# The first product's copy on DVE and every rest on Pool, in a kernel of linear attention and two MLPs

## The diff under test

The copy of the first product moves from ACT to DVE. The rests of g, and those of the first block's x, move from DVE to Pool, which makes the others already. Pool's subtractions are cut into pieces of 512 columns or fewer. On Pool and ACT the splits of weights and x around them change places: Pool makes the sums of weight blocks first, then the rests of g, and the rests of weights after them.

```diff
@@ Pool
             def blocks_rest(u):
                 n = prepared_up(u)
                 pool.wait_ge(up_hi, 2 * n + 1)
-                nc.gpsimd.tensor_tensor(up_w[u % 3][:, 1, 0:3, :], a_raw[:, n % 2, 0:3, :],
-                                        up_w[u % 3][:, 0, 0:3, :].bitcast(F32), ALU.subtract).then_inc(up_lo, 1)
+                for at in (slice(0, 2), slice(2, 3)):
+                    r = nc.gpsimd.tensor_tensor(up_w[u % 3][:, 1, at, :], a_raw[:, n % 2, at, :],
+                                                up_w[u % 3][:, 0, at, :].bitcast(F32), ALU.subtract)
+                r.then_inc(up_lo, 1)
...
+            def g_rest(q, j):
+                u = units_of(q)[-1]
+                at = (2, 3, 0, 1)[j]
+                pool.wait_ge(g_hi, 2 * q + j // 2 + 1)
+                nc.gpsimd.tensor_tensor(g_split[:, q % 2, 1, at, :], hid[:, u % 4, at, :],
+                                        g_split[:, q % 2, 0, at, :].bitcast(F32), ALU.subtract).then_inc(g_lo, 1)
...
                 pool.wait_ge(x_hi, OPS * blk + i + 1)
-                nc.gpsimd.tensor_tensor(x_ops[:, i, 1], src, x_ops[:, i, 0].bitcast(F32),
-                                        ALU.subtract).then_inc(x_lo, 1)
+                for k in range(2):
+                    r = nc.gpsimd.tensor_tensor(x_ops[:, i, 1, k], src[:, k], x_ops[:, i, 0, k].bitcast(F32),
+                                                ALU.subtract)
+                r.then_inc(x_lo, 1)
...
             for kind, n, q in steps():
                 blk, p, pairs = block_of(q)
                 if kind == "up":
+                    ends = n == last_unit(blk) and blk + 1 < 2 * NB
+                    if n + 3 < US and prepared_up(n + 3) is not None:
+                        block_sums(prepared_up(n + 3))
+                    if ends:
+                        for i in range(3):
+                            x_rest(blk + 1, i)
+                    if n == units_of(q)[-1]:
+                        for j in range(4):
+                            g_rest(q, j)
+                    if ends:
+                        for i in range(3, OPS):
+                            x_rest(blk + 1, i)
+                    if n == 0:
+                        dn_rest(1)
+                        divide(UNITS - 1, 1, BATCHES - 1, 1)
                     if n == U2 + 1:
                         dn_rest(Q2 + 1)
-                    if n + 3 < US and prepared_up(n + 3) is not None:
-                        block_sums(prepared_up(n + 3))
-                    if n == last_unit(blk) and blk + 1 < 2 * NB:
-                        for i in range(OPS):
-                            x_rest(blk + 1, i)
                     if n + 3 < US and prepared_up(n + 3) is not None:
                         blocks_rest(n + 3)
                         sums_rest(n + 3)
...
@@ ACT
-            def copy_s1(u):
-                hid_free(u)
-                act.wait_ge(prod_done, OPS * u + 1)
-                nc.scalar.copy(hid[:, u % 4, 3, :], bank_a[u % 2]).then_inc(s1_copied, 1)
...
                 if kind == "up":
-                    copy_s1(n)
                     if ends:
...
                     if n == 0:
-                        sums_top(2)
                         dn_top(1)
...
@@ DVE
+            def copy_first(u):
...
+                dve.wait_ge(prod_done, OPS * u + 1)
+                nc.vector.tensor_copy(hid[:, u % 4, 3, :], bank_a[u % 2]).then_inc(s1_copied, 1)
...
-            def g_rest(q, j):
-                u = units_of(q)[-1]
-                at = (2, 3, 0, 1)[j]
-                dve.wait_ge(g_hi, 2 * q + j // 2 + 1)
-                nc.vector.tensor_tensor(g_split[:, q % 2, 1, at, :], hid[:, u % 4, at, :],
-                                        g_split[:, q % 2, 0, at, :].bitcast(F32), ALU.subtract).then_inc(g_lo, 1)
...
                     first = n == units_of(q)[0]
+                    copy_first(n)
                     for i in range(5):
                         combine(n, i)
-                        if p == 1 and first and i < 4:
-                            g_rest(q - 1, i)
...
                     for i in range(results):
                         sum_up(q, i)
-                        if splits and results - 6 <= i < results - 2:
-                            g_rest(q + 1, i - results + 6)
```

More of the change, by code:

```diff
@@ L157, in linear_attention_then_two_mlps @@
         dn_landed = [sem(f"dn_landed{i}") for i in range(2)]
-        diff_set, x_hi, x0_lo, x_lo = sem("diff_set"), sem("x_hi"), sem("x0_lo"), sem("x_lo")
+        diff_set, x_hi, x_lo = sem("diff_set"), sem("x_hi"), sem("x_lo")
         prod_done, s1_copied, sum_set = sem("prod_done"), sem("s1_copied"), sem("sum_set")
@@ L304, in sums_rest @@
                 pool.wait_ge(up_hi, 2 * n + 2)
-                nc.gpsimd.tensor_tensor(up_w[u % 3][:, 1, 3:7, :], s_raw[:],
-                                        up_w[u % 3][:, 0, 3:7, :].bitcast(F32), ALU.subtract).then_inc(up_lo, 1)
+                for at in (slice(0, 2), slice(2, 4)):
+                    to = slice(at.start + 3, at.stop + 3)
+                    r = nc.gpsimd.tensor_tensor(up_w[u % 3][:, 1, to, :], s_raw[:, at, :],
+                                                up_w[u % 3][:, 0, to, :].bitcast(F32), ALU.subtract)
+                r.then_inc(up_lo, 1)
             def dn_rest(q):
@@ L310, in dn_rest @@
                 pool.wait_ge(dn_hi, n + 1)
-                nc.gpsimd.tensor_tensor(dn_w[:, q % 2, 1], d_raw[:], dn_w[:, q % 2, 0].bitcast(F32),
-                                        ALU.subtract).then_inc(dn_lo, 1)
+                for c in range(2):
+                    r = nc.gpsimd.tensor_tensor(dn_w[:, q % 2, 1, c], d_raw[:, c], dn_w[:, q % 2, 0, c].bitcast(F32),
+                                                ALU.subtract)
+                r.then_inc(dn_lo, 1)
+            def g_rest(q, j):
[4 more added lines that the diff above has]
+                                        g_split[:, q % 2, 0, at, :].bitcast(F32), ALU.subtract).then_inc(g_lo, 1)
             def x_rest(blk, i):
@@ L334, in _ @@
             sums_rest(0)
+            block_sums(1)
+            blocks_rest(1)
             with pool.Fori(0, BATCHES - 1) as b:
@@ L337, in _ @@
                 unit(lambda keys, m: rest(keys, 2 * b + 3, m), lambda g: divide(2 * b + 1, g, b, 1))
-            block_sums(1)
             divide(UNITS - 2, 0, BATCHES - 1, 0)
-            blocks_rest(1)
             sums_rest(1)
+            for i in range(3):
+                x_rest(0, i)
             divide(UNITS - 2, 1, BATCHES - 1, 0)
             block_sums(2)
+            for i in range(3, OPS):
+                x_rest(0, i)
             pool.wait_ge(kv_done, 2 * UNITS)
             blocks_rest(2)
+            sums_rest(2)
             dn_rest(0)
-            sums_rest(2)
             divide(UNITS - 1, 0, BATCHES - 1, 1)
-            dn_rest(1)
-            divide(UNITS - 1, 1, BATCHES - 1, 1)
             for kind, n, q in steps():
@@ L612, in up @@
                     if u == units_of(q)[0] and p == 0:
[L613 to L616, removed]
+                        pe.wait_ge(x_lo, OPS * blk + i + 1)
                     if i == 0 and u >= 2:
@@ L795, in _ @@
             sums_top(0)
+            blocks_top(1)
             with act.Fori(0, BATCHES - 1) as b:
@@ L802, in prepare_x @@
             def prepare_x(keys, m):
-                if keys and m == 1:
-                    blocks_top(1)
+                if keys and m == 0:
+                    sums_top(1)
                 if keys and m == 2:
@@ L810, in prepare_x, with prepare_ops @@
                     x_top(0, 0)
-                if not keys and m == 0:
-                    sums_top(1)
                 if not keys and m == 1:
+                    x_top(0, 1)
+            def prepare_ops(j):
+                if j == 1:
                     x_top(0, 2)
[L816 to L821, removed]
+                if j == 2:
                     act.wait_ge(q_lo, CUTS * UNITS)
                     act.wait_ge(proj_done, 2 * KB * UNITS)
-                    x_top(0, 4)
+                    x_top(0, 3)
             unit(UNITS - 1, 1, lambda h: copy_num(UNITS - 2, h), prepare_ops, prepare_x)
             copy_num(UNITS - 1, 1)
+            x_top(0, 4)
+            copy_num(UNITS - 1, 2)
             x_top(0, 5)
-            copy_num(UNITS - 1, 2)
             x_top(0, 6)
@@ L834, in _ @@
             blocks_top(2)
+            sums_top(2)
             dn_top(0)
[L837 to L844, removed]
-            def copy_s1(u):
-                hid_free(u)
-                act.wait_ge(prod_done, OPS * u + 1)
-                nc.scalar.copy(hid[:, u % 4, 3, :], bank_a[u % 2]).then_inc(s1_copied, 1)
             def relu_rest(u):
@@ L982, in differ @@
                 t = blk % NB
-                if i == 0 and k == 0 and blk >= 2:
-                    dve.wait_ge(x_lo, OPS * (blk - 1))
+                if i == 0 and k == 0 and blk >= 1:
+                    dve.wait_ge(x_lo, OPS * blk)
```

(19 more changed lines are left out.)

## The computation

```python
def _attn_ref(q, k, v, w_phi):                    # 4 batches, 8 heads, 576 rows, 64 wide, 128 features
    def phi(x):
        proj = np.einsum('bhsd,df->bhsf', x, w_phi)
        proj = proj - np.max(np.abs(proj), axis=-1, keepdims=True)
        return np.concatenate([np.exp(proj), np.exp(-proj)], axis=-1)
    q_p, k_p = (phi(q), phi(k))
    kv = np.einsum('bhsf,bhsd->bhfd', k_p, v)
    z = np.sum(k_p, axis=2)
    num = np.einsum('bhsf,bhfd->bhsd', q_p, kv)
    den = np.einsum('bhsf,bhf->bhs', q_p, z)[..., None] + 1e-06
    return num / den

x = attention output as (2304, 512)
r = np.maximum(x @ w_in, 0.0)                     # w_in 512 x 2048
x = (r * r) @ w_out                               # w_out 2048 x 512
gate = 1.0 / (1.0 + np.exp(-(x @ w_gate)))        # w_gate, w_val 512 x 1536
out = (gate * (x @ w_val)) @ w_out2               # 1536 x 512
```

## The kernel as it stood

| | before |
|---|---|
| median time | 1066.91 us |
| the profiled execution's own time | 1071.57 us |
| its span in the profile | 1069.7 us |
| PE busy | 1010.2 us (94%) |
| DVE busy | 684.5 us (64%) |
| ACT busy | 437.0 us (41%) |
| Pool busy | 322.9 us (30%) |
| mean granted TensorE clock | 0.98 |

### Profiler output for the unedited kernel

One profiled execution on the slowest core, in us unless ns is written; L12 is line 12 of the kernel. 1 busy time (PEld: TensorE's weight loads), 2 busy tenths in 40 slices (PEclk: granted clock), 3 DMA queues, 4 the chain that ended last, 5 costly groups with the idle time before them and its releaser, 6 DMA issues.

```text
span 1069.7 us, 15652 instructions
## 1 busy us (share of the span) xinstructions
PE 1010.2 (94%) x5856; PEld 961.9 (90%) x5856; DVE 684.5 (64%) x1074; ACT 437.0 (41%) x710; POOL 322.9 (30%) x246
## 2 busy tenths in 40 slices
PE   7999999849999899998999996999999999999998
PEld 6999999839999899998999986888898999889997
DVE  5687888947666555665656754666756556665555
ACT  5777777743554332353333533333312112221111
POOL 4433333565633200023002576775320001300000
PEclk9999999979999999999999998999999999999999
DMA  6322224255586444554443535676566465674621
GB/s 194 90 67 66 66 66 133 89 184 231 195 324 235 173 166 175 192 201 149 178 181 111 220 148 237 251 270 254 229 218 234 177 222 202 212 264 183 216 108 60
DMA packets 45215, 191.77 MB, mean 179 GB/s; under 512 B 22240, under 2 KB 24288, under 8 KB 32096
## 3 DMA queue, kind: packets, MB, share of 16 engines
q1 hardware_dynamic: 45008, 190.72, 49.7%
q10 hardware_dynamic: 144, 0.20, 0.1%
HBM read 134.81 MB, written 56.10 MB: 178 GB/s over the span
## 4 chain that ended last, share of the span: by engine, by line
PE 80%; DVE 8%; issue 6%; ACT 3%; POOL 2%; SPq 0%; ACTq 0%; DVEq 0%; DMA 0%; POOLq 0%
PE y_ps L653 16%; PE ab_ps L632 14%; PE bd_ps L632 13%; PE y_ps L657 11%; PE d_ps L632 5%; PE a_ps L632 5%; PE num_ps L554 5%; PE proj_ps L505 5%; PE kv_ps L524 5%; DVE g_split L1054 2%; DVE x L1070 1%; PE q_tr_ps L536 1%; DVE x_diff L998 1%; DVE hid L1076 1%; ACT g_split L879 1%
## 5 line engine op out<-in xcount | busy, mean ns | idle before, releaser
L653 PE MATMUL y_ps<-g_split,dn_w 128*128 128x384 f32 x1152 | 205.2, 335 | 5.3 <-DVE x L1070 3.7
L653 PEld LDWEIGHTS y_ps<-g_split,dn_w 128*128 128x128 f32 x1152 | 199.6, 188 | 8.3 <-issue 4.1
L1070 DVE TENSOR_TENSOR x<-y_ps,x 128x384 f32<-128x384 f32 (+1 forms) x258 | 154.4, 601 | 54.8 <-PE y_ps L653 37.1
L632 PE MATMUL ab_ps<-x_ops,up_w 128*128 128x384 f32 x900 | 173.9, 338 | 11.7 <-ACT hid L849 11.0
L632 PE MATMUL bd_ps<-x_ops,up_w 128*128 128x384 f32 x900 | 170.5, 341 | 2.7 <-DVE hid L1048 2.7
L632 PEld LDWEIGHTS ab_ps<-x_ops,up_w 128*128 128x128 f32 x900 | 159.3, 190 | 14.7 <-ACT hid L849 11.3
L1048 DVE TENSOR_TENSOR hid<-bd_ps,hid 128x384 f32<-128x384 f32 x150 | 82.9, 557 | 139.9 <-PE bd_ps L632 77.1
L632 PEld LDWEIGHTS bd_ps<-x_ops,up_w 128*128 128x128 f32 x900 | 161.6, 193 | 3.3 <-DVE hid L1048 3.3
L657 PE MATMUL y_ps<-dn_w,g_split 128*128 128x512 f32 x648 | 158.0, 397 | 1.7 <-DVE x L1070 1.3
L657 PEld LDWEIGHTS y_ps<-dn_w,g_split 128*128 128x128 f32 x648 | 118.5, 188 | 37.3 <-DVE x L1070 11.9
L1054 DVE TENSOR_TENSOR g_split<-hid,g_split 128x384 fp32r<-128x384 f32 x168 | 119.5, 711 | 5.5 <-ACT g_split L879 5.5
(11 more groups left out here) (68 smaller groups left out, 1224.5 us busy)
## 6 DMA issues: line engine op xcount, KB each, us to landing
up_w<-up_kept SPq DMA_DIRECT2D x40, 1792.0 KB, 7.4
up_kept<-up_w SPq DMA_DIRECT2D x20, 1792.0 KB, 8.4
dn_w<-dn_kept SPq DMA_DIRECT2D x28, 1024.0 KB, 4.8
dn_kept<-dn_w SPq DMA_DIRECT2D x14, 1024.0 KB, 8.6
d_raw<-w_out SPq DMA_DIRECT2D x14, 512.0 KB, 6.4
q_in<-q_t SPq DMA_DIRECT2D x8, 576.0 KB, 4.0
out<-x SPq DMA_DIRECT2D x18, 256.0 KB, 6.1
v_one<-v_n SPq DMA_DIRECT2D x32, 128.0 KB, 3.5
```

The source lines that it names most:

```text
L632: mm = nc.tensor.matmul(bank[u % 2], up_w[u % 3][:, wp, a, k * P:(k + 1) * P], x_ops[:, i, xp, k, :], start=i < 3 and k == 0 and m == 0, s ...
L653: mm = nc.tensor.matmul(y_ps[:, o % 2, 0:HALF], dn_w[:, q % 2, wp, c, n % KC * P:(n % KC + 1) * P], g, start=c == 0 and m == 0, stop=c == ...
L1070: nc.vector.tensor_tensor(to, of, to, ALU.add).then_inc(y_summed, 1)
```

## Measured

Change in run time: -3.3%.

| | before | after |
|---|---|---|
| median time | 1066.91 us | 1032.05 us (1031.5 to 1032.85) |
| ratio to before, 95% interval | | 0.9673 [0.9656, 0.969] |
| the profiled execution's own time | 1071.57 us | 1032.85 us |
| its span in the profile | 1069.7 us | 1031.1 us |
| PE busy | 1010.2 us | 1001.4 us |

The changed kernel is 34.9 us faster. Of the 38.6 us between the two spans, 29.8 are idle time of PE (1069.7 - 1010.2 = 59.5 before, 1031.1 - 1001.4 = 29.7 after), and 8.8 are busy time: the same 5856 matmuls took less. The profiled execution before was itself 4.7 us above the median and the one after 0.8 us, so up to about 4 of the 38.6 us belong to that one execution.

What follows compares the result with a forecast made beforehand. The prediction took PE to bound the kernel, busy 1010.2 of 1069.7 us. About 40 us removed and 4 us given back made 1066.9 - 40 + 4 = 1031 us, with a range of 1021 to 1046 us.

Steps and rivals of the forecast that it cites:

- Where the kernel is bound, and what held it: Whole kernel: PE bounds it; 34.7 of its 59.5 us idle are the fourth product's waits for ACT's late copy.
- On DVE the copy has no weights ahead of it, so nearly all of the 34.7 us should go.: Fourth product's waits for the copy: moved from ACT to DVE, it removes nearly all of 34.7 us.
- "Aftermath" of the gaps: Matmuls behind the two long gaps: their slowness (six take 2.29 us instead of 1.20) goes too, about 5 us.
- Pool's load: 168 rests on Pool, about 1.0 us each, add some 170 us; 13 to 15 us per first-MLP pair fits PE's 15.6.
- The rival: Down in 42 pairs: Pool's stretched pieces cost about 1 us each, time ends near 1072 us; chance of slower 0.07.
- Given back at block starts and ends, 3 to 5 us.: Block starts and ends: rests of g due about 7 us later, their chain as long; 3 to 5 us lost.

## Looking back

### Why the prediction was right in its sum and incomplete in its mechanism

The prediction was 1031 us (range 1021 to 1046), the kernel took 1032.05, 34.9 us less than 1066.91. The main cause is waiting in line: PE's fourth product of a unit stood waiting for ACT's copy of the first one out of its bank, and the copy stood behind other work in ACT's list, at the two longest waits behind a split of weights that waited for Pool. PE's waits for the copy fell from 34.7 to 7.0 us. But it takes two edits to have the gain. With the copy alone moved to DVE the kernel took 1051.96 us (16.7 us gained, beside 1068.63), with everything else and the copy left on ACT 1060.34 us (8.3 gained), with both 34.9. Putting ACT's splits later in its own list, with nothing moved between engines, gave 1052.66 us, so most of what the copy's move brings comes from its place in the list and not from the engine.

**Where the kernel is bound, and what held it.** The prediction said that PE is the bound and that 34.7 us of its idle time is waiting for the copy, late because ACT stands in a split that waits for Pool's sums. The bound and the 34.7 us were right: this waiting fell to 7.0 us (3 waits of 4.6 us together and 2 of 2.4 us). The reason holds for the two long ones of the twelve waits, 14.75 and 8.29 us. The second of them before the change, ACT and PE:

```profile
652.65 1.04 ACT L762 CAST up_w<-s_raw 128x1024 fp32r<-128x1024 f32 x1 [4.56 <-POOL s_raw L294]
...
654.13 4.21 PE L632 MATMUL ab_ps<-x_ops,up_w 128*128 128x384 f32 x12 [8.29 <-ACT hid L849]
```

The other ten, 11.7 us together, had the copy behind ACT's relu, squares, tops of g and splits that waited for nothing.

**"On DVE the copy has no weights ahead of it, so nearly all of the 34.7 us should go."** This is the step that failed, as an account of the gain. The wait did go from the copy, but ACT was still late, and the relu and the top of g stood behind the same wait. With the copy alone moved, DVE stood at a rest of g with the sums of y behind it, and PE waited 5.3 and 5.6 us at the first downs of the two MLPs instead. The prediction didn't ask what else stood behind ACT's wait. The gain came out as forecast because the change also cuts and reorders Pool's work, with the sums of weight blocks first: with the rests of g (g minus its top, which is its fp32r copy) left on DVE and everything else changed, the kernel took 1033.60 us. So far as the prediction gave these parts no us of their own, its number was met by luck. Of the 18.4 us between 1051.96 and 1033.60 us, two parts were tried alone, both with the rests of g on Pool: the cut is worth about 5 us and a part of the order about 6 (below). The remainder, with the new places of the first block's x rests and of the splits in attention, no run took apart.

**"Aftermath" of the gaps, estimated at 5 us.** The mechanism was right, and so was the size for the two gaps that it priced: the matmuls of the two units behind them were busy 10.4 and 9.9 us before and 7.8 and 7.7 after, 4.8 us less together. PE's busy time as a whole fell by 8.8 us, of which a part may belong to the one execution profiled before. What the term left out are slow matmuls behind shorter waits: behind a wait of 2.6 us the clock was 0.70 from 376 to 381 us, and that unit's matmuls went from 9.3 to 7.5 us. The granted clock before was 0.60 in the long gap (226 to 240 us) and 0.50, the lower of its two levels, in the 3 us behind it; again 0.50 from 654 to 658 us. After the change the lower level is still to be seen behind the remaining gap, 0.50 from 238 to 243 us, where the down's matmuls took 2.3 us more than before.

**Pool's load.** A piece of 384 columns was estimated at 1.0 us and 170 us in all; measured 1024 ns and 166.4 us. The reckoned 13 to 15 us of Pool in a pair of the first MLP were up to 15.5 of 15.6 us (264.7 to 280.3 us), in which PE had no gap, so it fitted as narrowly as was said. Behind the first down PE waited for no rest of g by more than 0.4 us. The rival, that Pool would make down wait by 1 us in each pair and end the kernel near 1072 us, didn't come about.

**Given back at block starts and ends, 3 to 5 us.** One wait of 4.5 us is there, but for another reason: at the first down Pool begins the rests of g at 234.15 us, behind a divide and the sums, though ACT had the tops ready at 229.55. It was the length of Pool's list and not that of the chain of relu and squares; where that chain stands alone, at the starts of the next two blocks, the wait was 0.4 us. At two block ends PE waits 2.5 and 1.8 us for the copy on DVE, where it had waited 2.1 and 0.7 us for another addition of DVE before, so those give back about 1.5 us.

**What the prediction left out.** Two parts of the change that it gave no us turned out to carry more than the move of the rests of g. Cutting Pool's subtractions to 512 columns is worth about 5 us (uncut 1037.66 us, ratio 0.9715 [0.9699, 0.9732] against 0.9673 [0.9656, 0.969]). Putting a rest of weights and a divide back ahead of Pool's sums costs about 6 us (1038.97 us, ratios 0.9726 and 0.9673), nearly all at the start of the first MLP, where PE waited 12.58 us instead of 4.50. Moving the 168 rests of g from DVE to Pool, which the prediction priced most carefully, changed nothing that the whole time shows (1033.60 us with them on DVE, ratios 0.9678 and 0.9673). In one trace of each kernel it costs 2.1 us at the start of the first MLP and saves 5.2 in the first block of the second and 1.6 behind it, 3.9 us over both MLPs, while attention, whose code is the same, ended 3.2 us later; what it is worth stays open.

On the cut, the Trainium skill's page "SBUF — State Buffer", section "Who interferes with whom", says that a DVE instruction with two SBUF inputs contends with a GpSimd instruction that reads SBUF, and one with at most one SBUF input (outside DVE's two-port modes) doesn't. The traces agree: DVE's difference of x, both inputs in SBUF, averaged 1172 and 1071 ns in the kernel with Pool's operations uncut and 905 and 926 ns with them cut, while its sum of a PSUM bank and an SBUF tile of the same size took 558 ns in spite of Pool's 512 us of work. Uncut, PE waited 5.2 us for sums of y that stood behind such differences.

### What to carry to other kernels

When PE waits for a short operation, find what that operation's engine waited for in the step before, and then list everything that stands behind that wait: moving the one victim that the profile names frees PE only until the next victim. The order inside an engine's list (here Pool's sums first, ACT's splits behind the copy) was worth as much here as moving the work to another engine (16.0 us with ACT's splits later, 16.7 with the copy on DVE), and can be tried first, since it moves no work. Where DVE works with two SBUF inputs beside Pool, keep Pool's operations short.

### What the hardware showed beyond what was expected

A DVE operation with two SBUF inputs can, by its timeline, wait out more than one Pool operation. With the rests of g back on DVE, one of 384 columns, 0.55 us when undisturbed, took 4.10 us. From the timelines of that kernel, DVE and then Pool:

```profile
226.49 4.10 DVE L1037 TENSOR_TENSOR g_split<-hid,g_split 128x384 fp32r<-128x384 f32 x1
...
226.71 1.42 POOL L260 TENSOR_TENSOR x<-num,den 128x576 f32<-128x576 f32 x1
...
228.09 0.72 POOL L289 TENSOR_TENSOR s_raw<-a_raw 128x256 f32<-128x256 f32 x1
...
228.77 0.72 POOL L290 TENSOR_TENSOR s_raw<-a_raw 128x256 f32<-128x256 f32 x1
229.45 0.72 POOL L292 TENSOR_TENSOR s_raw<-s_raw,a_raw 128x256 f32<-128x256 f32 x1
230.25 0.93 POOL L294 TENSOR_TENSOR s_raw<-a_raw,s_raw 128x256 f32<-128x256 f32 x1
```

Four Pool operations follow one another with no gap, and DVE is done 0.3 us after the fifth has begun, which itself takes 0.93 instead of 0.72 us; PE waited 2.8 us for the addition behind it. That DVE waited for Pool is read off these times; no run tried it. If it is so, cutting Pool's work shortens DVE's wait only where DVE gets a turn between the pieces; what decides that, these runs don't show.
